# Recurrent attention and two expert layers: the first three steps in two strips of the array, four evictions on VectorE

### What is the reference?

```python
# attention: a decayed state per head, (batch, heads, seq, dim) = (4, 8, 768, 48)
for t in range(S):
    state = alpha[:, :, t, :, None] * state + np.einsum('bhd,bhe->bhde', k[:, :, t], v[:, :, t])
    y[:, :, t] = np.einsum('bhd,bhde->bhe', q[:, :, t], state)
# gated layer, 3072 tokens, 384 -> 1536 -> 384
gate = 1.0 / (1.0 + np.exp(-(x @ w_gate)));  x = gate * (x @ w_val) @ w_out
# mixture of 4 experts, 384 -> 1024 -> 384
p = domain_probs / (domain_probs.sum(-1, keepdims=True) + 1e-09)
for e in range(E):
    out += p[:, e:e + 1] * (np.maximum(x @ w1[e], 0.0) @ w2[e])
```

### Which lines change?

It concerns the first three steps alone. In them YOUT and STATE use two strips of 64 rows in place of four of 32; the last level (5) takes one matmul of 64 keys for a pair in place of two of 32; level 4 is laid out like the lower levels, in two strips of 64 keys, so that its eviction takes two instructions in place of four. The evictions of four levels, (step, level) = (0, 5), (1, 4), (1, 5) and (2, 4), go from ScalarE to VectorE, as a new function that runs at set places of FIRST. ScalarE spreads the columns for (2, 4) ahead of the eviction of (2, 3), and VectorE makes the near sums of step 2 one task later.

```diff
--- before.py
+++ after.py
@@ -126,6 +126,8 @@
         FIRST += [(STATE, 0, 0), (YOUT, 0, 0), (TRK, 1, 0)]
 FIRST += [(YOUT, 1, 0), (STATE, 1, 0), (TRX, 0, 0), (TRX, 1, 0), (YOUT, 2, 0), (TRK, 2, 0), (TRX, 2, 0), (STATE, 2, 0)]
 LEAD = [(LVL, STEPS_T, n) for n in range(AHEAD)]
+
+FIRST_KEPT = {(LVL, 0, 5): (0, 5), (LVL, 2, 3): (1, 4), (LVL, 1, 5): (1, 5), (LVL, 2, 4): (2, 4)}
 assert len(FIRST) % ATT_BANKS == len(LEAD) % ATT_BANKS == len(SEQUENCE) % ATT_BANKS == 0
 assert [task for slot in FIRST_SLOTS for task in slot if task[0] != PREP][AHEAD:] == SEQUENCE
 
@@ -133,6 +135,16 @@
 def is_first(i, sc):
 
     return isinstance(i, int) and CHUNKS * i + sc < STEPS_T
+
+
+def lanes_of(i, sc):
+
+    return 2 if is_first(i, sc) else LANES
+
+
+def tiled_of(i, sc):
+
+    return LEVELS - 1 if is_first(i, sc) else TILED
 
 
 def buffer_of(i, sc):
@@ -505,6 +517,9 @@
                 return 16
             return i * (CHUNKS // 2 * 16) + 16 * ((sc + 1) // 2)
 
+        def kept_by_dve(i, sc, level):
+            return is_first(i, sc) and (sc, level) in FIRST_KEPT.values()
+
         def ynat_of(i, sc):
             return ynat1 if is_first(i, sc) and sc == 1 else ynat
 
@@ -676,6 +691,12 @@
 
         @block.tensor
         def _(pe):
+            def state_rows(i, sc, g):
+
+                if is_first(i, sc):
+                    return [slice(HB * g, HB * g + D)]
+                return slice(HB * g, HB * g + LW), slice(HB * g + LW, HB * g + D)
+
             def task(i, base, kind, j, level):
                 sc = base + j
                 p, chunk = buffer_of(i, sc), sc % CHUNKS
@@ -691,15 +712,19 @@
                     for a in range(PAIRS):
                         cols = QX[p][0:R, a]
                         dst = bank[:, a * C:(a + 1) * C].rearrange("s (g t) -> s g t", g=2)
-                        if level < TILED:
-                            for c in range(LANES):
-                                mine, right = slice(LW * c, LW * (c + 1)), slice(LW // 2 * c, LW // 2 * (c + 1))
+                        if level < tiled_of(i, sc):
+                            lanes = LANES if level < TILED else lanes_of(i, sc)
+                            for c in range(lanes):
+                                mine, right = slice(C // lanes * c, C // lanes * (c + 1)), slice(HC // lanes * c, HC // lanes * (c + 1))
                                 mm = pe.matmul(dst[mine, :, right], KQ[p][0:R, 1, a, mine], cols[:, :, right], start=True, stop=True)
-                        elif level == TILED:
+                        elif level < LEVELS - 1:
                             for n in range(2):
                                 lane, keys, right = HC * n + LW * (a % 2), HC * n, slice(LW * n, LW * (n + 1))
                                 mm = pe.matmul(dst[lane:lane + LW, :, right], KQ[p][0:R, 1, a, keys:keys + LW], cols[:, :, right],
                                                start=True, stop=True)
+                        elif is_first(i, sc):
+                            mine = slice(HC * (a % 2), HC * (a % 2 + 1))
+                            mm = pe.matmul(dst[mine], KQ[p][0:R, 1, a, 0:HC], cols, start=True, stop=True)
                         else:
                             for n in range(2):
                                 lane, keys = HC * (a % 2) + LW * n, LW * n
@@ -716,7 +741,8 @@
                         pe.wait_ge(kq_ready[p], per_level(i, sc, LEVELS - 1))
                         pe.wait_ge(state_ready, per_state(i, sc, 0))
                     pe.wait_ge(*rows_landed(i, sc))
-                    sides = [slice(LW * c, LW * (c + 1)) for c in range(LANES)]
+                    lanes = lanes_of(i, sc)
+                    sides = [slice(C // lanes * c, C // lanes * (c + 1)) for c in range(lanes)]
                     for a in range(PAIRS):
                         for mine in sides if chunk else ():
                             pe.matmul(bank[mine, a * 2 * D:(a + 1) * 2 * D], KQ[p][0:R, 0, a, mine], ST[0:R, a, :],
@@ -731,7 +757,7 @@
                     for a in range(PAIRS):
                         for g in range(2):
                             mine = slice((2 * a + g) * D, (2 * a + g + 1) * D)
-                            for rows in (slice(HB * g, HB * g + LW), slice(HB * g + LW, HB * g + D)):
+                            for rows in state_rows(i, sc, g):
                                 mm = pe.matmul(bank[rows, mine], Kn[:, a, rows], V[p][:, 0, mine], start=True, stop=True)
                     mm.then_inc(state_done, 1)
                 else:
@@ -923,12 +949,12 @@
                 if kind == PREP:
                     return
                 bank = PS[:, att_bank0 + bank_of((kind, j, level), base), :]
-                if kind == LVL and level >= MASKED:
+                if kind == LVL and level >= MASKED and not kept_by_dve(i, sc, level):
                     if level == MASKED:
                         act.wait_ge(level_kept[p], per_level(i, sc, MASKED - 1, MASKED))
                     act.wait_ge(level_done[p], per_level(i, sc, level))
                     h = 2 << level
-                    if level >= TILED:
+                    if level >= tiled_of(i, sc):
                         for parity in range(2):
                             for n in range(C // (2 * h)):
                                 at = slice(2 * h * n, 2 * h * n + h)
@@ -1060,6 +1086,10 @@
             spread_heads(0, 0, 0)
             spread_heads(0, 1, 0)
             for t in FIRST:
+                if t == (LVL, STEPS_T - 1, MASKED):
+                    next_columns(0, 0, *t)
+                    task(0, 0, *t)
+                    continue
                 task(0, 0, *t)
                 next_columns(0, 0, *t)
                 if t == (LVL, 0, 0):
@@ -1206,6 +1236,23 @@
                     dve.wait_ge(*decays_done(0, sc, n))
                 tot = tot_of(0, sc, 2 << n)[0:R].rearrange("p a (n w) -> p a n w", w=2)
                 dve.tensor_reduce(tot_of(0, sc, 4 << n)[0:R], tot, AX.X, ALU.mult).then_inc(first_decay[sc], 1)
+
+            def first_rectangles(sc, level):
+
+                h = 2 << level
+                bank = PS[:, att_bank0 + bank_of((LVL, sc, level), 0), :]
+                dve.wait_ge(rect_kept[sc], level - MASKED)
+                if level == LEVELS - 1:
+                    to = AT[sc][0:h, :, h:2 * h].rearrange("s (m q g) t -> s m q g t", q=2, g=2)
+                    for q in range(2):
+                        part = bank[h * q:h * (q + 1), :].rearrange("s (m q g t) -> s m q g t", m=2, q=2, g=2)
+                        done = dve.tensor_scalar(to[:, :, q], part[:, :, q], 1.0, None, ALU.mult)
+                else:
+                    for n in range(C // (2 * h)):
+                        at = slice(2 * h * n, 2 * h * n + h)
+                        to = AT[sc][at, :, 2 * h * n + h:2 * h * (n + 1)]
+                        done = dve.tensor_scalar(to, bank[at, :].rearrange("s (g n r) -> s g n r", g=H, r=h)[:, :, n, :], 1.0, None, ALU.mult)
+                done.then_inc(rect_kept[sc], 1)
 
             def near_sums(i, sc):
 
@@ -1304,12 +1351,14 @@
             prepare(0, 1, 1)
             dve.wait_ge(mask_in, 16)
             dve.wait_ge(at_clear, 1)
-            sums_after = {(LVL, 0, 3): 0, (LVL, 0, 4): 1, (LVL, 1, 5): 2}
+            sums_after = {(LVL, 0, 3): 0, (LVL, 0, 4): 1, (LVL, 2, 4): 2}
             for t in FIRST:
                 task(0, 0, *t)
                 if t == (LVL, 0, 0):
                     prepare(0, 2, 0)
                     prepare(0, 2, 1)
+                if t in FIRST_KEPT:
+                    first_rectangles(*FIRST_KEPT[t])
                 if t in sums_after:
                     near_sums(0, sums_after[t])
             prepare(0, STEPS_T, 0)
```

### What did one profiled run look like?

The page is one execution under the profiler, slowest core; times in us unless marked ns, Lnnn a source line. Parts: engine busy times, 40 slices in busy tenths (PEclk is TensorE's granted clock), DMA queues, the critical chain, the costliest instruction groups (busy, mean ns, idle before and its releaser), DMA issues.

```text
span 1384.5 us, 33971 instructions
## 1 busy us (share of the span) xinstructions
PE 1334.9 (96%) x13162; PEld 1233.1 (89%) x13162; DVE 858.8 (62%) x1335; ACT 744.0 (54%) x1515; POOL 969.2 (70%) x942
## 2 busy tenths in 40 slices
PE   3889999999899999999999999999999999999998
PEld 2778999998899999998999999999989999999998
DVE  7685656656465656343666666666766666666666
ACT  6564645455455455346555555555755555555552
POOL 6686545545455547478889898987897777777772
PEclk9999999999999999999999999999999999999999
DMA  9413221312121312001010101010121010101001
GB/s 327 123 56 111 82 85 56 110 56 91 49 84 56 110 56 91 13 13 58 24 46 25 45 25 43 26 42 29 40 94 44 25 45 25 44 23 45 23 11 69
DMA packets 42429, 83.80 MB, mean 61 GB/s; under 512 B 5824, under 2 KB 31168, under 8 KB 42304
## 3 DMA queue, kind: packets, MB, share of 16 engines
q1 hardware_dynamic: 42304, 82.01, 18.6%
HBM read 77.28 MB, written 4.72 MB: 59 GB/s over the span
## 4 chain that ended last, share of the span: by engine, by line
PE 78%; issue 7%; POOL 6%; DMA 4%; DVE 3%; ACT 1%; SPq 1%; POOLq 0%; DVEq 0%; ACTq 0%
PE PS L872 28%; PE PS L861 24%; PE PS L756 14%; PE PS L766 7%; DMA V<-in_v 3%; POOL row L1487 1%; PE PS L697 1%; POOL TOT L1470 1%; PE PS L726 1%; PE PS L722 1%; DVE KQ L1186 1%; POOL row L1480 1%; POOL hs1l L1510 1%; POOL hs0l L1510 1%; POOL y_near L1493 1%
## 5 line engine op out<-in xcount | busy, mean ns | idle before, releaser
L1426 DVE SCALAR_TENSOR_TENSOR acc<-PS,prob,acc 128x384 f32<-128x384 f32 x360 | 221.9, 616 | 209.5 <-PE PS L872 209.5
L967 ACT ACTIVATE QX<-KQ 48x256 f32<-48x256 f32 x288 | 120.7, 419 | 127.6 <-DVE KQ L1186 104.1
L1088 ACT ACTIVATE mixed<-PS 128x512 f32<-128x512 f32 x192 | 112.6, 589 | 89.8 <-PE PS L861 89.0
L1186 DVE TENSOR_TENSOR KQ<-KQ,TOT 112x512 f32<-112x512 f32 (+1 forms) x126 | 116.8, 951 | 36.0 <-PE PS L706 11.9
L1279 DVE TENSOR_TENSOR hid<-PS,hid 128x384 f32<-128x384 f32 x96 | 53.4, 556 | 126.1 <-PE PS L756 112.9
L1116 ACT ACTIVATE mixed<-mixed 128x512 f32<-128x512 f32 x192 | 118.4, 617 | 0.0
L1510 POOL TENSOR_TENSOR hs1l<-hid,hs1h 128x384 fp32r<-128x384 f32 x48 | 55.4, 1154 | 77.8 <-ACT hs1h L986 77.8
L1510 POOL TENSOR_TENSOR hs0l<-hid,hs0h 128x384 fp32r<-128x384 f32 x48 | 55.1, 1148 | 67.2 <-ACT hs0h L986 67.2
L1115 ACT ACTIVATE H_1h<-mixed 128x512 fp32r<-128x512 f32 x32 | 20.3, 634 | 130.5 <-DVE mixed L1400 130.5
L697 PE MATMUL PS<-QX,KQ 112*32 112x32 f32 x3072 | 48.8, 204 | 34.7 <-ACT QX L967 20.3
L697 PEld LDWEIGHTS PS<-QX,KQ 112*32 112x32 f32 x3072 | 41.0, 116 | 43.3 <-issue 27.1
(11 more groups left out here) (538 smaller groups left out, 4971.3 us busy)
## 6 DMA issues: line engine op xcount, KB each, us to landing
row<-in_rows SPq DMA_DIRECT2D x24, 768.0 KB, 4.4
KQ<-in_qka SPq DMA_DIRECT2D x24, 672.0 KB, 4.7
rawA<-in_w SPq DMA_DIRECT2D x32, 384.0 KB, 3.1
rawB<-in_w SPq DMA_DIRECT2D x32, 384.0 KB, 3.2
V<-in_v SPq DMA_DIRECT2D x24, 384.0 KB, 4.9
out_y<-acc SPq DMA_DIRECT2D x24, 192.0 KB, 2.6
raw<-in_w_gate SPq DMA_DIRECT2D x3, 768.0 KB, 13.9
raw<-in_w_val SPq DMA_DIRECT2D x3, 768.0 KB, 13.5
```

Of the source, the lines that this page charges most:

```text
L967: done = nc.scalar.activation(QX[p][rows, :, g, :].rearrange("d a (n t) -> d a n t", t=2 << level), right, ACT.Copy)
L1088: nc.scalar.activation(mixed[:, COPIED[g], :], PS[:, hidden_banks[HIDDEN[g]], :], ACT.Copy).then_inc(copied, 1)
L1186: dve.tensor_tensor(x, x, y, ALU.mult).then_inc(kq_ready[p], 1)
L1426: dve.scalar_tensor_tensor(out=to, in0=result, scalar=weight, in1=to, op0=ALU.mult, op1=ALU.add).then_inc(acc_ready, 1)
```

### What were the times without the change?

| what | value |
|---|---|
| time, three runs | 1389.51, 1392.65, 1392.78 us |
| profiled execution: time, span | 1386.33 us, 1384.5 us |
| granted TensorE clock, mean | 0.999 |
| busy, whole span | PE 96%, PEld 89%, POOL 70%, DVE 62%, ACT 54% |
| busy, 26 to 32 us (6 us) | PE 3.05, DVE 5.08, ACT 5.59, POOL 4.36 us |
| busy, 32 to 37 us (5 us) | PE 2.94, DVE 2.51, ACT 4.77, POOL 4.92 us |
| busy, 37 to 43 us (6 us) | PE 6.00, DVE 3.37, ACT 4.03, POOL 5.92 us |
| busy, 43 to 47 us (4 us) | PE 3.04, DVE 2.74, ACT 0.98, POOL 3.56 us |
| busy, 60 to 80 us (20 us) | PE 18.16, DVE 19.61, ACT 16.44, POOL 12.85 us |

### What happened to the run time?

Change in run time: -0.79%.

The changed kernel takes 1378.61 us (median of 5 runs, 1377.82 to 1383.10); the kernel before, in runs beside it, 1391.67 us (1388.50 to 1392.78). The ratio is 0.9921, 95% interval 0.9901 to 0.9942: faster by about 0.8%, some 11 us. In the later comparisons of this study the kernel before had medians of 1388.81, 1387.66 and 1388.52 us over 29, 17 and 30 runs, with single runs from 1383.80 to 1397.46. The profiled executions differ by less than the medians, 1386.33 to 1378.81 us, since that of before was one of its quicker ones.

The account below looks back on a forecast made before the run. In the first 53 us waits lie mostly on ScalarE (26 to 37 us), then TensorE. ScalarE's 1.3 us and TensorE's 2.2 make 3.5 us, plus 0.3 for the invisible wait: 1388.8 us, range 1385.5 to 1392.0.

Parts of the forecast that it names:

- A start of the dense work earlier by x ends the kernel earlier by about x.: Dense work behind the first 53 us: TensorE is 96% busy there, so an earlier start was passed on whole to the end.
- ScalarE's relief: First three steps: cheaper eviction of (0, 4), those of (0, 5) and (1, 4) moved away; 1.3 of 2.2 us counted.
- Level (2, 5): TensorE, step 2's last level: from 1.01 to about 0.65 us, 0.35 us less.
- VectorE has room: VectorE in the first three steps: room for four evictions of some 0.8 us each.
- First state and output at half the instructions: TensorE, 0.91 and 1.28 us, taken as priced by instruction: half as many matmuls give 0.4 and 0.6 us back.
- the 0.35 us counted for the two: TensorE, the two later states in the first three steps: 0.35 us taken off.
- Output of step 2: TensorE, 45.24 to 47.31 us: 0.5 us taken off, since its columns stream as long as before.
- The output of step 1: TensorE in the first three steps: left as it is, no saving counted.
- The 1.84 us of waiting at the last state: TensorE waits for nothing visible: may shrink with fewer instructions, or grow if what it waits for is timed; 0.3 us added.
- The strongest case against: First three steps: wider strips no cheaper, VectorE's evictions delay step and banks, issue gap grows; about 1394 us; slower 0.07.

### Why was the prediction wrong?

The forecast was 1388.8 us, 1385.5 to 1392.0, with 3.5 us from the first three steps and 0.3 us from a wait in them; the kernel takes 1378.6. The main cause of the gain is not in the work of the steps that were changed. The change makes TensorE's program 400 instructions shorter, and that moves all later code relative to the 256-instruction packets in which instructions arrive. Before, the head of the loop over the tiles lay 44 instructions ahead of a packet's boundary, so at the jump back TensorE waited for one packet, ran 44 instructions and waited again, 0.87 and 2.58 us, after which it ran at half its clock for a few us; after, it waits 0.57 us once. Across this jump alone the profiled executions differ by 4.4 of the 7.5 us between their spans. With 28 useless matmuls (112 instructions) put at TensorE's idle beginning the kernel before takes 1380.2 us against 1388.5, with no strip or eviction changed; with 144 idle instructions added the changed kernel goes back to 1385.5 us.

Point by point:

- "A start of the dense work earlier by x ends the kernel earlier by about x." This step failed, and it carried the sum. The dense work started 2.8 us earlier and the profiled span was 7.5 us shorter. With the 28 useless matmuls in the kernel before the dense work started 0.9 us later than before (56.7 against 55.9 us), and the span was 7.4 us shorter. The step takes the rest of the program as fixed, but a change of TensorE's instruction count moves where the rest waits.
- ScalarE's relief, 1.3 us counted. The size was about right: from the start of level (0, 5) to that of level (2, 4) TensorE takes 7.65 us before and 6.47 after (6.62 with the evictions moved alone, 6.36 with the strips alone). It was then lost. Level (2, 5) waits in the changed kernel for its bank, that is for VectorE's update of the state, which comes behind the evictions and the later near sums: from the start of (2, 4) to its own 4.8 us pass instead of 3.8. With the evictions moved alone the kernel took 1389.2 us, ratio 1.0006. "VectorE has room" was true by its busy share and false for its place in the chain.
- First state and output at half the instructions, 1.0 us counted. Wrong: together they lasted from 37.33 to 39.70 us before and from 36.26 to 38.82 after, 2.4 and 2.6 us. Half as many matmuls, each of 64 rows in place of 32, took as long as all of them before, so the price was not by the instruction. The state of step 1 shows the same, 0.55 and 0.53 us, and that of step 2, 0.54 us without its wait (in the kernel before with the 28 matmuls) and 0.56: nothing of the 0.35 us counted for the two.
- Level 4, whose layout changes too, has no price on TensorE in the forecast. It became dearer: (2, 4) takes 1.12 us instead of 0.66, with 16 matmuls both times.
- Level (2, 5), 0.35 us counted, 1.01 to 0.66 us measured. The number is right by luck. The kernel before with 112 increments behind the start, the same code up to there, takes 0.65 us for it, and the changed kernel with 256 increments takes 1.12 (below: before, before with 112 increments, changed, changed with 256):

```profile
40.56 1.08 PE L706 MATMUL PS<-QX,KQ 112*32 112x128 f32 x16
39.03 0.65 PE L708 MATMUL PS<-QX,KQ 112*32 112x128 f32 x16
40.14 0.66 PE L727 MATMUL PS<-QX,KQ 112*64 112x128 f32 x8 [0.61 <-DVE ST L1313]
40.16 1.12 PE L729 MATMUL PS<-QX,KQ 112*64 112x128 f32 x8 [0.37 <-DVE ST L1324]
```

What decides is whether the level begins ahead of the first record of the granted clock, which is at 41.67, 38.84, 39.15 and 43.68 us in these four, each time with 1.00; ahead of it nothing is recorded, and TensorE's durations there are longer. It is the same in the other profiles: the level as two strips takes 0.66 us in the five in which it begins behind that record and 1.12 in the three in which it begins ahead of it. Half as many matmuls saved nothing at either clock.
- Output of step 2, 0.5 us counted: 0.26, from 2.07 to 1.81 us. Of the 2.07, 0.16 are a wait at another packet boundary, and in four further profiles at the full clock the four strips took 1.56, 1.62, 1.90 and 2.05 us, while the two strips took 1.80 or 1.81 in all eight. So a saving by the strips is not shown here either. The output of step 1, left as it was in the forecast, grew from 0.34 to 0.40 us a pair of heads.
- The 1.84 us of waiting at the last state: 0.3 us counted, all but 0 left. The forecast named both ways in which it could go and could not choose, since it did not ask what the wait was. It stands at one of the boundaries, a multiple of 256 instructions from the other such waits. It is most of what the start won: from the first dense matmul, of 256 columns, to the first of 384 columns 7.6 us pass before, 5.6 after, and 5.6 in the kernel before with the 28 matmuls, where this wait is gone.
- The strongest case against, wider strips without an advantage and VectorE in the way: right about the mechanism in the first three steps, and wrong about the time for the reason above.

What the strips are worth by themselves stays open; the runs leave between nothing and 3 us for it. Of the start's 2.8 us, 2.0 are the wait at the last state, which is a matter of place. The other 0.8, up to the end of the third output, is less than one and the same code differs by: it ends that output at 47.3 us in the profile of the kernel before and at 45.2 in that with 112 increments, which come later. At the same place of the loop's head the change was still 3 us ahead twice (1385.5 with 144 instructions more, beside 1388.8 for the kernel before; 1378.6 beside 1381.5 for the kernel before with 112 more). Beside the kernel before with the 28 matmuls, which has lost the wait at the last state too and got one of 1.15 us elsewhere, it was 1.6 us ahead (1378.6 and 1380.2). The run meant to part them, with 100 dummy matmuls put back at the start, also delayed the first level by 3.5 us.

### What carries over to other kernels?

Where a trace shows an engine waiting for nothing visible, count its instructions up to each such wait; if the positions share a remainder modulo 256, the wait is for code. Then the time of a change in a long unrolled program with a loop holds two things, what the change does and how far it moves the code, and the second can be measured by itself: add some idle instructions to the kernel before, and put back the saved ones in the changed kernel, at a place where the engine has time. A part that got shorter in one pair of profiles should be looked up in profiles of the same code before it is put down to the change, and beside the clock at which it ran. The head of a loop should not lie a few dozen instructions ahead of a boundary; with short instructions at the head, 44 or 60 ahead went with 7 us more in all here.

### What did the runs show of the hardware?

- An instruction packet of 16,384 bytes that is asked for at the jump back costs TensorE 0.4 to 1.1 us; a second one needed 44 or 60 instructions later costs 2.4 to 2.9 us more. In a linear stretch a boundary among short matmuls cost anything from nothing to 3.5 us, and 87 of the 88 waits at boundaries are in front of the attention's matmuls and transposes; one, of 0.51 us, is in front of a dense one.
- After such waits the granted clock fell to 0.50 in some executions. In the kernel before, the dense matmuls behind the jump followed each other at 0.32 us instead of 0.17. In the run with 48 dummy instructions at the start the clock was at 0.50 from 53 to 60 us. The changed kernel's profiled execution has no such stretch between its first levels and its end. That the kernel before spread over 1383.8 to 1397.5 us and the changed one over 1377.8 to 1383.1 would fit this, but was not tested by itself.
- A row of 112 semaphore increments on TensorE took up to 17.91 us, the time of the first matmul behind them: at most 0.16 us each (17.91 / 112), and long enough to delay it by 9.8 us. Spread over the dense matmuls, one ahead of each, 256 of them cost nothing that shows (1377.4 against 1378.6 us).
- The full clock came at another time in each profile: its first record lies between 37.9 and 46.4 us, and at 54.0 us in the kernel with increments at its very start. Level (2, 5) took 0.65 or 0.66 us in the six in which it began behind that record and 1.08 to 1.12 us in the six in which it began ahead of it; in the other two the clock fell or a wait came in its middle.
- The simple picture that half as many matmuls, twice as wide in rows, save half of an issue-bound time did not hold: first state and output stayed at 2.4 to 2.6 us, level (2, 5) at 0.65 and 0.66 us at the full clock and at 1.08 and 1.12 us ahead of it. Where the number of matmuls stayed and the strips got wider, at level 4, the time grew from 0.66 to 1.12 us.
